# Routing tokens to experts a quarter at a time, during the attention

## The chip, the cores and the metric

The kernel runs on one core of one Trainium2 chip. The metric is the time of one launch on the device in microseconds. Arithmetic is float32, each product of the two networks made from three float32r products of operands split into an upper and a lower part. The core's engines are TensorE (PE), VectorE (DVE), ScalarE (ACT), GpSimd (POOL) and SyncE (SP), which only issues transfers here; they run their own instruction streams in order and meet through semaphores.

## The reference

Three stages, each on the result of the one before.

```python
# attention: q, k, v, alpha are [4, 8, 768, 48]
for t in range(S):
    state = alpha[:, :, t, :, None] * state + einsum('bhd,bhe->bhde', k[:, :, t], v[:, :, t])
    y[:, :, t] = einsum('bhd,bhde->bhe', q[:, :, t], state)
x = y.transpose(0, 2, 1, 3).reshape(3072, 384)

# mixture of 8 experts, one expert per token
logits = normalised(x) @ normalised(expert_emb).T / tau
expert = argmax(logits);  gate = softmax(logits)[expert]
x2[token] = gate * (relu(x[token] @ w1[expert]) @ w2[expert])     # 384 -> 1024 -> 384

# second network on all tokens, 384 -> 2048 -> 384
h = x2 @ w_in
out = where(h > 0, h, exp(min(h, 0)) - 1) @ w_out
```

## The kernel before

**Attention.** The 32 heads are worked in 16 pairs (`PAIRS`). A round `n` takes pair `n` through products and the pairs next to it through loads, transposes and writes; `ROUND_PE`, `ROUND_VE`, `ROUND_AC` and `ROUND_PO` write out the order of the steps of a round on each engine, with the lag of each step. Four pairs (`PPB`) make one of the four batches, 768 tokens in six tiles of 128 (`C`). The step `Yn` (L615) puts the attention's result, turned to tokens by channels, in `x_all`, which holds all 3072 tokens. `La` and `Lb` (L520) make router logits out of the same data, `LA` (L560) adds them up in `LR`; `SS` (L624) sums the squares of each token on ScalarE, one or two tiles a round. Sync loads `nat_*` and `vn` for the rounds ahead, one queue for all; in seven rounds it fills `sorted_x` in DRAM with zeros (L399), and in round 9 loads the raw weights of expert 0 (L781), while GpSimd loads their rounded upper part (L797) after that round.

**Router.** `ladder` is a list of instructions of which each waits for the one before on semaphore `s_c`; engines take theirs with `climb`. After the last pair it finds each token's expert (`onehot`), counts with two matmuls how many tokens of the same expert precede (L700, L701), and gives each token a row in `sorted_x`, where the experts follow one another, each rounded up to whole tiles of 128: 31 tiles (`TILES`). `scatter` on GpSimd then sends 24 tiles of rows there by indirect transfers (L763). `eid` says which expert a tile has. The rest of the ladder makes `gate`.

**Experts** (functions with `_d`). For each tile: row load `xd` from ScalarE's queue, four tiles ahead; transposes `XT`; split in `xdTh`, `xdTl`; `M1`, `Re` (relu), transposes `HT`, split `He`, `M2`, copy `Ye` to `yd`, stored in `sorted_y` from ScalarE's queue. PE's order in a tile is HT0, HT1, M1 of the next tile, XT of the one after, M2. GpSimd splits the weights of the experts ahead (L804); two experts fit in memory. Rounds of two tiles run in a hardware loop.

**Second network** (functions with `_e`). Six groups of four tiles. Per group: gather the tokens from `sorted_y` by `slot`, in token order (L972, GpSimd), multiply by the gate (L1077), transpose (L1017), split, then 16 blocks of `H` (L1034), the activation (`E`, `M`, `G`), split (`G` on ScalarE, `L` on DVE) and `O` (L1049), which adds up in four banks. Sync stores the outputs (L1127). `wi_h` and `wi_l` take the memory of the even experts' weights, `wo_h` and `wo_l` that of the odd ones, the last expert among them. Gathers of the first group and loads of `wo` wait on GpSimd for the last M2:

```python
            peD.wait(po, "M2", TILES - 1)
            tiles_of = [(TILES + 1) // 2, TILES // 2]
            for i in range(2):
                po.wait_ge(s_yd[i], 16 * tiles_of[i] + 16)
            for t in range(GT):
                gather(0, t)
            for i in range(2):
                po_upper(po, 1, i)
```

With the inputs used, the experts get 418, 365, 379, 426, 395, 371, 351 and 367 tokens: 27 tiles; the other four of the 31 are worked on with the last expert's weights and nobody reads their result.

## Time and profile before

| | |
|---|---|
| median of three runs | 984.71 us (981.94 to 986.24) |
| profiled execution | 987.5 us, span 985.5 us |
| mean granted clock of PE | 0.950 |
| busy: PE, DVE, ScalarE, GpSimd | 905.7, 429.2, 318.1, 229.0 us |
| moved by DMA | 114.88 MB |
| attention, from the start to the last LR add | 197.6 us |
| first expert matmul (M1) to last (M2) | 244.2 to 549.8 us |
| first matmul of the second network's O to the last copy | 573.8 to 981.6 us |

Times in the profile are microseconds from the start of the span. "Idle before" an instruction is the time that its engine sat waiting ahead of it, and the name behind the arrow is what ended the wait. A suffix q (SPq, ACTq) is an engine's queue or sequencer, where transfers are issued. Several like instructions in a row stand in one line with their count, and the length is that of all of them.

### The profile page before, as it was taken

What the parts mean: (1) busy time and instruction counts of PE and PEld (TensorE: products, weight loads), DVE (VectorE), ACT (ScalarE), POOL (GpSimd) and SP (SyncE); (2) the same over time, 40 slices, a digit from 0 to 9 for tenths busy, and PEclk for the clock granted to TensorE, in tenths of its full rate; (3) what the DMA queues carried; (4) which work ended last, traced back from release to release, by engine and by line L of the source; (5) the groups of instructions that cost most, each with busy time, mean ns of one, the idle gap of its engine ahead of it and who ended that gap; (6) DMA issues with size and microseconds to landing.
All of it is one profiled execution on the core that took longest, in us unless ns stands there. A gap on an engine that the chain in (4) does not pass through costs nothing. (4 is left out here: it accounts for less than half of the span.)

```text
span 985.5 us, 17050 instructions
## 1 busy us (share of the span) xinstructions
PE 905.7 (92%) x5813; PEld 801.8 (81%) x5814; DVE 429.2 (44%) x770; ACT 318.1 (32%) x665; POOL 229.0 (23%) x180
## 2 busy tenths in 40 slices
PE   7999989911999999999999489999999999999997
PEld 5888878700799999999998379999999999998996
DVE  6888875640122222222222164444544544544443
ACT  2444543520222222222222123333333332333322
POOL 2000100645515652464360371000010010000000
PEclk7999997955999999999999699999999999999999
DMA  7587894425639785768380361010000010000000
GB/s 157 109 201 191 200 317 95 126 103 200 209 112 292 239 253 179 253 182 278 82 254 17 95 190 36 1 44 22 32 24 8 32 32 0 32 0 1 33 1 32
DMA packets 153743, 114.88 MB, mean 117 GB/s; under 512 B 103642, under 2 KB 145250, under 8 KB 153698
## 3 DMA queue, kind: packets, MB, share of 16 engines
q1 hardware_dynamic: 124802, 61.17, 22.5%
q0 software_dynamic: 19968, 40.90, 13.9%
q10 hardware_dynamic: 8928, 12.19, 3.8%
q8 instruction: 30, 0.49, 0.2%
q14 instruction: 15, 0.12, 0.0%
HBM read 92.61 MB, written 21.63 MB: 116 GB/s over the span
## 5 line engine op out<-in xcount | busy, mean ns | idle before, releaser
L856 PE MATMUL bank<-WX,hdTh 128*128 x496 | 130.2, 343 | 2.0 <-DVE hdTl L921 2.0
L842 PE MATMUL bank<-WX,xdTh 128*128 x372 | 120.2, 405 | 2.2 <-DVEq L301 2.0
L1034 PE MATMUL bank<-xT_l,wi_h 128*128 128x512 f32 x288 | 114.5, 397 | 0.0
L1034 PE MATMUL bank<-xT_h,wi_l 128*128 128x512 f32 x288 | 114.4, 397 | 0.0
L1034 PE MATMUL bank<-xT_h,wi_h 128*128 128x512 f32 x288 | 113.4, 394 | 0.5 <-PEq L301 0.3
L804 POOL TENSOR_TENSOR WX<-raw_w,WX 128x3072 fp32r<-128x3072 f32 x16 | 110.2, 6891 | 8.3 <-DMA WX<-moe_w 8.1
L1088 ACT ACTIVATE g_h<-gg 128x512 fp32r<-128x512 f32 x96 | 60.7, 632 | 133.7 <-PE bank L1049 70.9
L1110 DVE TENSOR_SCALAR em<-ee 128x512 f32<-128x512 f32 x96 | 43.5, 453 | 130.6 <-ACT ee L1085 121.7
L1119 DVE TENSOR_TENSOR g_l<-gg,g_h 128x512 fp32r<-128x512 f32 x96 | 69.7, 726 | 65.0 <-ACT g_h L1088 64.1
L1085 ACT ACTIVATE ee<-bank 128x512 f32<-128x512 f32 x96 | 57.3, 597 | 122.4 <-PE bank L1034 122.4
L856 PEld LDWEIGHTS bank<-WX,hdTh 128*128 128x128 f32 x496 | 89.2, 190 | 2.4 <-issue 2.3
L1049 PE MATMUL bank<-wo_h,g_h 128*128 128x384 f32 x384 | 84.1, 340 | 3.7 <-DVEq L301 2.7
L856 PE MATMUL bank<-WX,hdTl 128*128 x248 | 84.0, 339 | 0.0
L1049 PE MATMUL bank<-wo_l,g_h 128*128 128x384 f32 x384 | 82.9, 337 | 0.0
L842 PEld LDWEIGHTS bank<-WX,xdTh 128*128 128x128 f32 x372 | 69.1, 193 | 16.0 <-issue 2.9
L1049 PE MATMUL bank<-wo_h,g_l 128*128 128x384 f32 x384 | 82.0, 334 | 0.0
L972 POOL DMA_INDIRECT xg<-sorted_y,slot x24 | 22.9, 954 | 242.4 <-ACT xs L1077 203.5
L1049 PEld LDWEIGHTS bank<-wo_h,g_h 128*128 128x128 f32 x384 | 68.7, 188 | 12.2 <-issue 3.1
L914 DVE TENSOR_TENSOR xdTl<-bank,xdTh 128x384 fp32r<-128x384 f32 x31 | 17.3, 558 | 136.7 <-ACT xdTh L896 106.0
L887 ACT ACTIVATE hdTh<-bank 128x512 fp32r<-128x512 f32 x62 | 33.7, 595 | 132.0 <-PE bank L865 132.0
L842 PE MATMUL bank<-WX,xdTl 128*128 x186 | 74.1, 399 | 0.0
L1115 DVE SCALAR_TENSOR_TENSOR gg<-bank,em 128x512 f32<-128x512 f32 x96 | 66.4, 692 | 10.0 <-DVE em L1110 1.9
(158 smaller groups left out, 1392.0 us busy)
## 6 DMA issues: line engine op xcount, KB each, us to landing
WX<-moe_w POOLq DMA_DIRECT2D x16, 1536.0 KB, 8.1
raw_w<-moe_w SPq DMA_DIRECT2D x16, 1536.0 KB, 7.0
xd<-sorted_x ACTq DMA_DIRECT2D x31, 192.0 KB, 2.5
sorted_y<-yd ACTq DMA_DIRECT2D x31, 192.0 KB, 2.6
nat_a<-alpha SPq DMA_DIRECT2D x32, 144.0 KB, 2.7
nat_k<-k SPq DMA_DIRECT2D x32, 144.0 KB, 3.6
nat_q<-q SPq DMA_DIRECT2D x32, 144.0 KB, 2.8
vn<-v SPq DMA_DIRECT2D x32, 144.0 KB, 3.0
```

The costliest lines, as they stand in the source:

```text
L804: po.tensor_tensor(lower[:, cols], raw[x][:, :], upper[:, cols].bitcast(F32), ALU.subtract).then_inc(s_w, 1)
L842: last = pe.matmul(bank[3 + f][:, :], xdT[1 - u][a][:, k * P:(k + 1) * P], WX[:, bass.ds(off + (b * WE + k * F + f * COLS), COLS)], start= ...
L856: last = pe.matmul(bank[5][:, 0:DM], hdT[a][:, k * P:(k + 1) * P], WX[:, bass.ds(off + (b * WE + KD * F + k * DM), DM)], start=(k == 0 and ...
L887: return ac.activation(hdT[0][:, i * COLS:(i + 1) * COLS], bank[1 + i][:, :], ACT.Copy)
L972: po.indirect_dma_start(out=xg[t][:, :], out_offset=None, in_=YS, in_offset=bass.IndirectOffsetOnAxis(ap=slot[:, GT * g + t:GT * g + t + 1 ...
L1034: last = pe.matmul(bank[4 + i % 2][:, :], a[:, k, w], b[:, k, :], start=(k == 0 and m == 0), stop=(k == KD - 1 and m == 2))
L1049: last = pe.matmul(bank[t][:, 0:DM], a[i % 2][:, t * P:(t + 1) * P], b[:, i, :], start=(i == 0 and m == 0), stop=(i == K2 - 1 and m == 2))
L1085: return ac.activation(ee[i % 2][:, :], bank[4 + i % 2][:, :], ACT.Exp)
L1088: return ac.activation(g_h[i % 2][:, :], gg[i % 2][:, :], ACT.Copy)
L1110: return ve.tensor_scalar(em[i % 2][:, :], ee[i % 2][:, :], 1.0, -1.0, ALU.min, ALU.add)
L1115: return ve.scalar_tensor_tensor(out=gg[i % 2][:, :], in0=bank[4 + i % 2][:, :], scalar=0.0, in1=em[i % 2][:, :], op0=ALU.max, op1=ALU.add)
L1119: return ve.tensor_tensor(g_l[i % 2][:, :], gg[i % 2][:, :], g_h[i % 2][:, :].bitcast(F32), ALU.subtract)
```

## The change

Routing is done a batch (a quarter) at a time, in the four rounds after the batch's last pair.

- *Regions.* `sorted_x` gets a region of 3200 rows for every expert, so that a token's row needs only the counts of the batches before (`seg`, carried on in `Rd`). Rows are 386 wide: 384 channels, gate, token number. There are no zero fills, but one store of 128 zero rows behind each expert's last token, and one at the end for the tiles that no expert has.
- *Router in the rounds.* `ROUTE_VE` gives DVE 6, 8, 9 and 3 small instructions in the four rounds, set between its attention steps; `CT` gives PE the two count matmuls; ScalarE gets `SS` (three in each of the first two rounds), `Gs` (Sqrt) and `Gq` (Exp); GpSimd `ID` (token numbers) and, a batch later, two scatters in each of three rounds. The last batch is routed after attention, and its six scatters stand at the end. `ROUNDS` ends three rounds later.
- *Buffers.* Three `xb` buffers of a batch take the place of `x_all`.
- *Expert 0.* Raw loads in rounds 4 and 7, upper parts after rounds 9 and 11. Its splits (`lower_part`) stand behind the last scatters.
- *Ladder.* 22 instructions work out, from the counts, each tile's first row (`row`), expert (`kth`), and first row of its result (`dst`).
- *Experts.* ScalarE waits for the whole ladder, all scatters and zero rows; row loads read their address from `row` by a register load, with five buffers `xd` instead of two; the copy to `yd` multiplies by the gate and takes the token number along; stores read `dst`. Results are packed one expert behind the other, so a store overwrites the rest of the tile before and waits for its store.
- *Second network.* It takes the rows of `sorted_y` as they lie: one plain load a group (`sp_tokens`, Sync), no gating; the outputs go to their tokens by indirect transfers from GpSimd. The first group's load waits only for the first 12 tiles, and its transposes and splits (`ffn_head`) are put into the last expert tile. Output stores leave Sync's queue.
- *Loops.* The hardware loops of both networks are unrolled.

```diff
+    XW = DM + 2
+    YW = DM + 1
+    REGION = N + P
+    XROWS = E * REGION
+    XR = 5
+    BATCHES = TT // C
...
+    XS = nc.dram_tensor("sorted_x", [XROWS + P, XW], F32, kind="Internal").ap()
+    YS = nc.dram_tensor("sorted_y", [N + P, YW], F32, kind="Internal").ap()
...
+        ROUTE_VE = (("Rl", "Rx", "Rm", "Rc", "Rb", "Ro"), ("Rt", "Rs", "Rn", "Rw", "Rp", "Rr", "Ri", "Rd"),
+                    ("Nb", "Nc", "Nd", "Ne", "Nf", "Ng", "Nl", "Nx", "Nk"), ("Ns", "Na", "Nr"))
...
+        def steps_po(n):
+            b, r = batch_of(n)
+            out_ = steps_of(ROUND_PO, n)
+            if r == 0:
+                out_.append(("ID", b))
+            if b == BATCHES - 1 and r == PPB - 1:
+                out_ += [("SC", j) for j in range(TT - C, TT)]
+            if b and r < 3:
+                at_ = [i for i, x in enumerate(out_) if x[0] == "Gm"]
+                at_ = at_[0] + 1 if at_ else 0
+                out_[at_:at_] = [("SC", (b - 1) * C + r * 2 + i) for i in range(2)]
+            return out_
...
-                if 2 <= n < 2 + CLEARS:
-                    clear(n - 2)
-                if n == 2 + CLEARS:
-                    for x in range(2):
-                        raw_load(sp, 0, x)
+                if n == 2:
+                    sp.dma_start(XS[XROWS:XROWS + P, :], zero_row[:, :]).then_inc(s_zero, 16)
+                if n in (4, 7):
+                    raw_load(sp, 0, (n - 4) // 3)
...
+                if kind == "CT":
+                    veA.wait(pe, "Ro", n)
+                    for x, lhsT in enumerate((before, ones)):
+                        last = pe.matmul(bank[6][:, CT_AT + x * C * E:CT_AT + (x + 1) * C * E], lhsT[:, :], flat(onehot),
+                                         start=True, stop=True, skip_group_check=True)
+                    return last
...
+                if name == "SC":
+                    b, c = divmod(n, C)
+                    acA.wait(po, "Yn1", b * PPB + PPB - 1)
+                    veA.wait(po, "Ri", b)
+                    veA.wait(po, "Nr", b)
+                    poA.wait(po, "ID", b)
+                    return po.indirect_dma_start(out=XS, out_offset=bass.IndirectOffsetOnAxis(ap=slot[:, n:n + 1], axis=0),
+                                                 in_=xb[b % 3][:, c, :], in_offset=None)
...
+                if n in (9, 11):
+                    upper_load(po, 0, (n - 9) // 2)
...
+            def store(t):
+                veD.wait(ac, "Ye", t)
+                if t:
+                    ac.wait_ge(s_yd[(t - 1) % 2], 16 * ((t - 1) // 2 + 1))
+                to = ac.value_load(dst[0:1, t:t + 1], min_val=0, max_val=N)
+                ac.dma_start(YS[bass.ds(to, P), :], yd[t % 2][:, :]).then_inc(s_yd[t % 2], 16)
...
+                        x = (n + 4) % XR
+                        at_ = ac.value_load(row[0:1, n + 4:n + 5], min_val=0, max_val=XROWS)
+                        ac.dma_start(xd[x][:, :], XS[bass.ds(at_, P), :]).then_inc(s_xd[x], 16)
...
+            ac.wait_ge(s_c, len(ladder))
+            for b in range(BATCHES):
+                ac.wait_ge(s_scat[b], 16 * C)
+            ac.wait_ge(s_zero, 16 * E + 16)
+            return one_by_one(ac, acD, emit, -4), store
...
-                ve.wait_ge(s_yd[u], (n - u) * 8 + 16)
-                return ve.tensor_copy(yd[u][:, :], bank[5][:, 0:DM])
-
-            rounds_d(ve, veD, emit)
+                if n >= 2:
+                    ve.wait_ge(s_yd[u], n // 2 * 16)
+                x = xd[n % XR]
+                ve.tensor_copy(yd[u][:, DM:YW], x[:, DM + 1:XW])
+                return ve.tensor_scalar(yd[u][:, 0:DM], bank[5][:, 0:DM], x[:, DM:DM + 1], None, ALU.mult)
...
+        def sp_tokens(sp, g):
+            stored = min(GT * (g + 1) + E, TILES)
+            for i in range(2):
+                sp.wait_ge(s_yd[i], 16 * ((stored + 1 - i) // 2))
+            if g:
+                peE.wait(sp, f"T{KD - 1}", g - 2)
+                sp.wait_ge(s_id, g)
+            sp.dma_start(xg[:, :, :], YS[g * GT * P:(g + 1) * GT * P, :].rearrange("(t p) d -> p t d", p=P)).then_inc(s_g, 16)
...
+            token_ids(0)
             peD.wait(po, "M2", TILES - 1)
-            tiles_of = [(TILES + 1) // 2, TILES // 2]
-            for i in range(2):
-                po.wait_ge(s_yd[i], 16 * tiles_of[i] + 16)
-            for t in range(GT):
-                gather(0, t)
             for i in range(2):
                 po_upper(po, 1, i)
             for i in range(PARTS):
                 po_lower(po, 1, i)
                 if i + 2 < PARTS:
                     po_upper(po, 1, i + 2)
+            token_ids(1)
+            for g in range(GROUPS):
+                for t in range(GT):
+                    (acE if t % 2 else veE).wait(po, f"O{t}", g + 1)
+                    po.wait_ge(s_id, g + 1)
+                    po.indirect_dma_start(out=out, out_offset=bass.IndirectOffsetOnAxis(ap=idi[:, GT * g + t:GT * g + t + 1], axis=0),
+                                          in_=of[t][:, :], in_offset=None).then_inc(s_out[t], 16)
+                if g + 2 < GROUPS:
+                    token_ids(g + 2)
...
+            sp.wait_ge(s_c, n_zoff)
+            for e in range(E):
+                at_ = sp.value_load(zoff[0:1, e:e + 1], min_val=0, max_val=XROWS - P)
+                sp.dma_start(XS[bass.ds(at_, P), :], zero_row[:, :]).then_inc(s_zero, 16)
             sp_experts(sp)
+            sp_tokens(sp, 0)
             sp_ffn(sp)
-            sp_e(sp)
+            for g in range(1, GROUPS):
+                sp_tokens(sp, g)
...
-            scatter(po)
-            po.wait_ge(s_scat, 16 * TT)
...
+            e = pe_e(pe)
+            d = pe_d(pe, lambda: e(-1, 0))
+            for n in range(-4, TILES):
+                d(n, n % 2)
+            rounds_e(e)
```

## Rows read from the trace of the kernel before

**Rows 1.** The page, slices of 24.6 us: busy tenths of PE, granted clock.

```profile
PE   7999989911999999999999489999999999999997
...
PEclk7999997955999999999999699999999999999999
```

**Rows 2.** Timeline of GpSimd in attention: start, length, instruction, idle before and releaser.

```profile
141.77 0.67 POOL L634 COPY a<-al 128x6 f32<-128x6 f32 x1 [6.72 <-ACT al L601]
...
163.11 0.19 POOL L634 COPY a<-al 128x6 f32<-128x6 f32 x1 [17.59 <-ACT al L601]
```

**Rows 3.** Timeline of PE, the wait in attention.

```profile
145.67 0.90 PE L449 MATMUL bank<-ident,nat_k 128*128 128x128 f32 x3 [3.17 <-DMA nat_k<-k]
```

**Rows 4.** Timeline of Sync's DMA queue in attention.

```profile
113.63 0.55 SPq L399 DMA_DIRECT2D sorted_x<-zero_row  x1
...
125.44 5.72 SPq L781 DMA_DIRECT2D raw_w<-moe_w  x2
131.20 8.91 SPq L383 DMA_DIRECT2D nat_k<-k  x2
```

**Rows 5.** Timelines between attention and experts: DVE, GpSimd, ScalarE, PE.

```profile
197.35 0.21 DVE L560 TENSOR_TENSOR LR<-bank,LR 128x48 f32<-128x48 f32 x1 [4.20 <-PE bank L520]
...
206.56 1.30 POOL L763 DMA_INDIRECT sorted_x<-x_all,slot  x1 [14.33 <-DVE end_i L725]
...
236.00 0.96 POOL L763 DMA_INDIRECT sorted_x<-x_all,slot  x1 [0.30 <-issue]
...
198.78 0.41 ACT L615 ACTIVATE x_all<-bank 128x288 f32<-128x288 f32 x1 [0.64 <-PE bank L513]
...
238.74 3.94 ACTq L891 DMA_DIRECT2D xd<-sorted_x  x3
...
244.24 1.22 PE L842 MATMUL bank<-WX,xdTh 128*128 x2 [2.03 <-DVEq L301]
```

**Rows 6.** Timeline of PE between the two networks.

```profile
543.75 0.61 PE L856 MATMUL bank<-WX,hdTh 128*128 x2 [2.04 <-DVE hdTl L921]
...
549.45 0.34 PE L856 MATMUL bank<-WX,hdTl 128*128 x1
...
573.76 0.94 PE L1049 MATMUL bank<-wo_h,g_h 128*128 128x384 f32 x4 [2.67 <-DVEq L301]
...
578.00 0.87 PE L1049 MATMUL bank<-wo_h,g_h 128*128 128x384 f32 x4
```

**Rows 7.** Timeline of Sync's DMA queue, the last stores.

```profile
981.08 2.38 SPq L1127 DMA_DIRECT2D out<-of  x4
```

**Rows 8.** Timeline of DVE: an attention round, a ladder instruction.

```profile
116.09 0.21 DVE L558 COPY LR<-bank 128x48 f32<-128x48 f32 x1 [1.18 <-PE bank L520]
...
121.59 1.02 DVE L582 TENSOR_TENSOR qh<-bank,inv 128x384 f32<-128x384 f32 x2
...
203.46 0.17 DVE L712 CAST nt_f<-nt_i 128x8 f32<-128x8 int32 x1
```

**Rows 9.** Timeline of PE, the next round's first matmuls.

```profile
123.38 0.83 PE L471 MATMUL bank<-qh,kh 48*128 48x128 f32 x10
```

**Rows 10.** Groups of instructions: busy us, mean ns, idle before.

```profile
L804 POOL TENSOR_TENSOR WX<-raw_w,WX 128x3072 fp32r<-128x3072 f32 x16 | 110.2, 6891 | 8.3 <-DMA WX<-moe_w 8.1
...
L959 POOL TENSOR_TENSOR wo_l<-raw_o,wo_h 128x768 fp32r<-128x768 f32 x8 | 14.9, 1867 | 6.5 <-DMA wo_h<-moe_w_out 6.2
...
L745 ACT ACT_TABLE_LOAD x1 | 1.3, 1283 | 0.0
```

**Rows 11.** Timeline of ScalarE at the end of a round with two squares.

```profile
122.58 0.52 ACT L624 ACTIVATE sq<-x_all 128x384 f32<-128x384 f32 x1
...
123.49 0.49 ACT L611 ACTIVATE yts<-bank 128x384 f32<-128x384 f32 x1 [0.30 <-PE bank L501]
```

**Rows 12.** Line 820, register loads of PE: ns min/median/max, first and last start.

```profile
L820 PEldq TENSOR_LOAD <-eid x62: 297/304/589, 242.6 to 540.8; - x62
```

**Rows 13.** DMA issues by line: KB each, median us to landing.

```profile
wo_h<-moe_w_out POOLq DMA_DIRECT2D x8, 384.0 KB, 4.3
```

More of the change, by code:

```diff
@@ L220, in build @@
         s_c = sem("s_c")
-        s_scat = sem("s_scat")
+        s_scat = [sem(f"s_scat{b}") for b in range(BATCHES)]
         s_raw = [sem(f"s_raw{x}") for x in "12"]
@@ L224, in build @@
         s_w = sem("s_w")
-        s_xd = [sem(f"s_xd{i}") for i in range(2)]
+        s_xd = [sem(f"s_xd{i}") for i in range(XR)]
         s_yd = [sem(f"s_yd{i}") for i in range(2)]
@@ new lines, in steps_pe, with steps_ve @@
+        def steps_pe(n):
+            b, r = batch_of(n)
+            out_ = steps_of(ROUND_PE, n)
+            if r == 1:
+                out_.insert(len(out_) and [x for x, _ in out_].index("Lb") + 1, ("CT", b))
+            return out_
+        def steps_ve(n):
+            b, r = batch_of(n)
+            mine, route, out_ = steps_of(ROUND_VE, n), [(x, b) for x in ROUTE_VE[r]] if r is not None else [], []
+            for i, x in enumerate(mine):
+                out_.append(x)
+                if route and x[0] not in ("G", "M0") and (i >= 2 or r > 1):
+                    out_.append(route.pop(0))
+            return out_ + route
@@ L289, in build, with one_by_one @@
                     + ["X0", "X1", f"M{last}", f"G{last}", "X2", f"L{last}"], 2)
-        def rounds(eng, steps, emit, ahead, lo, hi, end, unroll):
-            assert (hi - lo) % unroll == 0
+        def one_by_one(eng, steps, emit, ahead):
             idle = [steps.k * (steps.lead + ahead)]
@@ L317, in rounds @@
                 idle[0] = 0
-            for n in range(ahead, lo):
-                one(n, n % unroll)
-            with eng.Fori(0, (hi - lo) // unroll) as it:
-                for u in range(unroll):
-                    one(it * unroll + (lo + u), (lo + u) % unroll)
-            for n in range(hi, end):
-                one(n, n % unroll)
+            return one
         def known(n, test):
@@ L756, in climb @@
                     make(eng).then_inc(s_c, 1)
-        def scatter(po):
-            po.wait_ge(s_c, n_slot)
-            po.wait_ge(s_zero, 16 * (PAIRS // 2 - 1))
-            acA.wait(po, "Yn1", PAIRS - 1)
-            for j in range(TT):
-                po.indirect_dma_start(out=XS, out_offset=bass.IndirectOffsetOnAxis(ap=slot[:, j:j + 1], axis=0),
-                                      in_=x_all[:, j * DM:(j + 1) * DM], in_offset=None).then_inc(s_scat, 16)
-        def rounds_d(eng, steps, emit):
-            hi = (TILES - 4) // 2 * 2
-            rounds(eng, steps, emit, -4, 2, hi, TILES, 2)
         def tile_ok(n):
@@ L960, in po_lower, with rounds_e @@
                              ffn_part(UPPER[x], x, i).bitcast(F32), ALU.subtract).then_inc(SPLIT[x], 1)
-        def rounds_e(eng, steps, emit):
-            rounds(eng, steps, emit, -1, 1, GROUPS - 1, GROUPS + 1, 1)
+        def rounds_e(one):
+            for n in range(GROUPS + 1):
+                one(n, 0)
         def group_ok(n):
@@ L1051, in emit @@
                 return last
[L1053 removed]
+            return one_by_one(pe, peE, emit, -1)
         def output(eng, copy, t, n):
@@ L1168, in _ @@
             climb(ve, "vector", n_emb, len(ladder))
-            ve_d(ve)
-            ve_e(ve)
+            e = ve_e(ve)
+            d = ve_d(ve, lambda: e(-1, 0))
+            for n in range(-4, TILES):
+                d(n, n % 2)
+            rounds_e(e)
         @block.tensor
```

486 lines of the change are left out of this document (280 added, 206 removed).

## Prediction

> **What bounds the kernel now.** I read the page's slices first, then each engine's timeline where they show TensorE (PE) idle or its clock low. PE is over 90% busy at nearly full clock almost throughout [rows 1]. Four places are not PE-bound. (a) Slices 5 to 6, inside attention: GpSimd's copy, one a round, waits 6.72 us in an ordinary round of 10.48 us and once 17.59 us, so that round lost 10.87 us [rows 2]. PE waited 3.17 us for a load of k [rows 3] and then ran on at 1.2 instead of 2.4 GHz (the dip in the clock row). Sync's queue shows why: the raw loads of expert 0 took 5.72 us to issue and the k loads behind them 8.91 us [rows 4], while GpSimd's queue carried expert 0's other 3 MB. (b) From the last LR add to the first expert matmul, 197.35 to 244.24 us [rows 5]: the router is a ladder on VectorE (DVE), then 24 scatters go out one after the other, 206.56 to 236.96. (c) Between the networks: the last M2 matmul ends at 549.79 us, the first O matmul starts at 573.76, 23.97 us later [rows 6], for the last store, gathers, gating, transposes and the start of wo. (d) The end: four stores issued in 2.38 us from 981.08 [rows 7], in a span of 985.5.
>
> **The change against these four.**
>
> *Attention, the stall.* The zero fills (some 6 MB) go, and each load of expert 0 moves to a round of its own (4 and 7 on Sync, after 9 and 11 on GpSimd). The last fill, 1344 KB at 113.63 us, about one such load, issued in 0.55 us and led to no wait of PE [rows 4]; so I take the stall as gone: -10.9. Bounds: -10.9 and 0.
>
> *Attention, VectorE.* 26 small instructions a quarter (6, 8, 9 and 3 in four rounds); three quarters lie in attention rounds, 78 instructions. One of 48 columns takes 0.21 us, one of 8 columns 0.17, 0.205 from start to start [rows 8]. At 0.2 that is 1.2, 1.6, 1.8, 0.6 us a round. DVE waits 1.18 us a round for the L matmuls, and Qh0 (the first half of a pair of 1.02 us from 121.59) ends some 1.2 us before A0 uses it at 123.38 [rows 8, 9]. So 1.6 and 1.8 overrun by 0.4 and 0.6, the others by nothing; some is caught up later: 0.7 a quarter, +2.0. Bounds: 0 (all in idle time), and 78 x 0.21 = 16 less the slack of nine rounds (10.8) = 5.
>
> *Attention, ScalarE.* Three squares in each of two rounds, Sqrt in the second, Exp in the third. Sqrt and Exp each reload the table, 1283 ns [rows 10]. In a round with two squares (start to start some 0.65 us) ScalarE was left 0.30 us before yts [rows 11]. A third square, a table and the root (0.22) come to 2.15, so yts is 1.85 us late; some 0.85 of it goes into ScalarE's next idle gap, KT1 waits 1.0. The first quarter finds Sqrt loaded: 2 x 1.0 = +2.0. Bounds: 0 and 3 x 1.85 = 5.5. The load ahead of Exp runs beside the wait for its input and fits in a round without squares.
> The Trainium skill (ScalarE: Activation LUTs, What ACT_TABLE_LOAD costs) adds a drain of about 1380 ns to each switch. The row shows no idle time before the load [rows 10]. By the page the two rounds and the root at the end would cost some 4 us more, near 947; I go by the row.
>
> *Attention, the rest.* Count matmuls of 48 columns, four passes at some 0.06 us, three quarters: +0.75. Splitting expert 0's weights moves behind attention, where it can no longer slow DVE: up to -0.5, taken as 0. The scatters of three quarters, two a round, 2.5 us, fit into GpSimd's wait of 6.7 us [rows 2]: 0; without that wait they would delay the next gam by as much, up to 2.5 us in nine rounds, which I exclude since the wait is there in each. Attention: -10.9 + 2.0 + 2.0 + 0.75 = -6.1.
>
> *From attention to the experts*, counted from the last LR add (197.35 = 0). Six router instructions, 0.25 each: 1.7; counts and the copy back to 2.6. ScalarE copies the last rows until 1.84 [rows 5], then six squares (3.9), table and Sqrt (1.5): 7.25. Nine DVE instructions: 9.4; Exp and three more: 10.5. Six scatters at 1.265 (23 steps from 206.56 to 236.00 were 29.4 [rows 5], 1.28 each): issued by 18.2, landed by 19.9. Beside it 22 ladder instructions of 0.2 to 0.45 end at about 17. Sync stores eight zero rows, each behind a register load, 0.30 and 0.15 for the address work [rows 12], 0.55 to issue [rows 4]: 1.0 each, 8.2, and 2 to land: 21. ScalarE waits for all of it and reads its register (0.45); from its first row load to M1 it takes 244.24 - 238.74 = 5.5 [rows 5]. M1 starts at 27.0; it was 46.9: -19.9. GpSimd splits w1 after the scatters, 18.2 + 6.9 [rows 10] = 25.1, in time; w2 by 32, asked for at 43; expert 1 by 56, asked for at about 67 (expert 0 fills four tiles of 9.5 us). Bounds: M1 at 24 (zero rows wholly beside the scatters, nothing else late), and at 33 (zero rows twice as dear): -22.9 and -13.9.
> The Trainium skill (DMA: Bandwidth & Descriptors, Latency and other measured facts) gives a register load a floor of about 600 ns. The rows have 0.30. By 600 the zero rows would end 2.4 us later and M1 start at 29.4.
>
> *Inside the experts.* PE paces them and its work stays. ScalarE gets a register load before each store, 0.45 us; the split hidden tiles are ready about 1.8 us before M2 asks for them, so it is hidden. With that cover gone it would cost 31 x 0.45 = 14 us. Rows grow by eight bytes and are loaded four tiles ahead; the gate rides on the copy to yd that is made anyway. 0.
>
> *Between the networks.* The first group's transposes move ahead of the last M2, into PE's wait of 2.04 us there [rows 6]; the short stretch of low clock that followed may go: -1.0, bounds -2 and 0. Then H0 follows M2 at once. The first O needs L0: two H of 2.1 us (H and O together repeat in 4.24 [rows 6]) and the wait of 2.67 that stood between H1 and O: 6.9. And it needs wo, whose memory holds the last expert until then: 0.1, 4.3 to land [rows 13], 1.87 for the split [rows 10], up to 0.7 of interference: 7.0. Against 23.97: -17.0. Bounds: 6.3 and 9.5, so -17.7 and -14.5.
>
> *Second network.* Gathers and ScalarE's gating go; PE is full there [rows 1] and covers them. Output stores become scatters, with the ids converted on the idle GpSimd: 0 until the last group.
>
> *The end.* Four scatters at 1.28 from 981.0 are issued by about 985.1; the last lands some 2.7 after its start (236.00 to 238.74 [rows 5]), at 987.6. Against 985.5, with the block's end, +2.3. Bounds +1.5 and +4.
>
> **Sum.** -6.1 - 19.9 - 1.0 - 17.0 + 2.3 = -41.7 us. The profiled run took 987.5 (span 985.5), 2.8 above the median of the three timed runs, 984.7; the difference should carry over: 943.0.
>
> **Rivals.**
> *The stall stays.* Scatters now share the queues with the same loads, and one load of 1.5 MB is twice an ordinary fill. Against: no two large loads go together now. +10.9: 954. Chance 0.15.
> *New waits drop PE's clock in attention.* The wait of 3.17 us made a loss of 10.87, so 7.7 came from the clock [rows 2, 3]. A wait of a microsecond behind the root might do the same. Against: PE's wait of 2.67 us before the first O was followed by matmuls at full pace [rows 6]. One or two such: 951 to 959. Chance 0.13.
> *The seams give only part.* Something in the long list that the experts wait for is late, or wo is: the high bounds of both, +6.0 and +2.5: 951 to 952. Chance 0.09.
> *A queue undoes it.* The moved transposes or scatters end up behind something that comes as late as before: 17 to 20 us given back, 960 to 963. Chance 0.03.
> *VectorE becomes the bound, and the kernel slower.* Each of the 78 instructions waits for its predecessor's semaphore in an in-order queue. At c us each attention grows by 78c - 10.8; the other terms are -43.7, so it decides at c = 0.70. At 0.9 the kernel would take 984.7 + 15.7 = 1000. Against: 0.205 from start to start in just such a ladder [rows 8]. Chance 0.02.
> The forecast itself: 0.58.
>
> **Numbers.** The forecast's own range is 936 to 951, from its terms' bounds, which will hardly all fall on one side. The range of 935 to 960 takes in the stall, the clock and the partial seams. A measurement of this kernel tells 0.5%, about 5 us, from no change. Faster by more: 0.96; within: 0.01; slower: 0.03 (VectorE, and what I have not seen).
>
> **What would show it.** No attention round above 12 us; rounds with a root about 1 us longer; the last LR add near 191.2; M1 27 us behind it; H0 straight behind the last M2 and less than 3 us of wait before the first O; four scatters at the end. I am wrong if PE waits for nat loads or has a low clock in slices 2 to 6, if M1 waits for split weights, or if a new wait stands in each tile or group.

## The result and the profile of the changed kernel

The changed kernel takes 959.33 us (median of 4 runs, 958.14 to 960.36), the kernel before 985.48 us on the same chip (4 runs, 981.94 to 990.21): ratio 0.9731, 95% interval 0.9687 to 0.9776. The profiled run took 958.14 us with a span of 956.4, against 987.5 and 985.5. The forecast was 943.0: right in sign, but 16.3 us below the median. The median lies 0.7 us inside the range of 935 to 960, which had been widened for the rivals, and outside the forecast's own 936 to 951. Between the two profiles 41.7 us were promised and 29.1 measured. The rest of the 16.3 is that the forecast took 2.8 us off, as the profiled execution before the change lay that much above its median, and that the one after it lies 1.2 us below.

The profiles, cut at the same six events, say where the 12.6 us between 41.7 and 29.1 are missing. "Again" is a second profile of the same changed kernel, taken with the last experiments.

| stretch | before | after | again | after - before | forecast |
|---|---|---|---|---|---|
| start to last LR add | 197.35 | 192.18 | 192.46 | -5.2 | -6.1 |
| to the experts' first matmul | 46.89 | 28.98 | 29.02 | -17.9 | -19.9 |
| to the end of the last M2 matmul | 305.55 | 309.87 | 309.24 | +4.3 | -1.0 |
| to the first O matmul | 23.97 | 7.25 | 7.13 | -16.7 | -17.0 |
| to the end of the last copy to of | 407.80 | 408.28 | 408.27 | +0.5 | 0 |
| to the end of the span | 3.94 | 9.84 | 9.88 | +5.9 | +2.3 |
| span | 985.5 | 956.4 | 956.0 | -29.1 | -41.7 |

The page of the changed kernel, slices of 23.9 us (for before: [rows 1]).

```profile
PE   7999999806999999999999899999999999999994
...
PEclk9999999957999999999999999999999999999998
```

The 7 in the seventh digit of before's clock, where the stall was, is a 9. Of the first seam, digits 9 and 10 of PE, 0 and 6 are left in place of 1 and 1; of the second, digit 23, an 8 in place of a 4. GpSimd's timeline in attention, the copies that mark the rounds (start, length, instruction, idle before; for before: [rows 2]):

```profile
107.88 1.19 POOL L797 COPY a<-al 128x6 f32<-128x6 f32 x1 [4.10 <-ACT al L755]
...
118.74 1.27 POOL L797 COPY a<-al 128x6 f32<-128x6 f32 x1 [4.15 <-ACT al L755]
...
131.35 0.19 POOL L797 COPY a<-al 128x6 f32<-128x6 f32 x1 [5.76 <-ACT al L755]
...
141.83 0.67 POOL L797 COPY a<-al 128x6 f32<-128x6 f32 x1 [7.21 <-ACT al L755]
...
152.32 1.18 POOL L797 COPY a<-al 128x6 f32<-128x6 f32 x1 [4.22 <-ACT al L755]
```

The round of 21.34 us is gone (141.83 to 152.32 is 10.49), and one of 12.61 is new, behind 118.74. PE and ScalarE there (two timelines of one profile; for ScalarE before: [rows 11]):

```profile
113.45 0.40 PE L568 MATMUL bank<-onehot,before 128*128 128x48 f32 x2
113.69 0.39 PE L568 MATMUL bank<-onehot,ones 128*128 128x48 f32 x2
...
124.11 0.44 PE L508 MATMUL bank<-ident,kh 128*128 128x128 f32 x2 [0.49 <-ACT ktsb L751]
...
125.50 1.17 PE L519 MATMUL bank<-qh,kh 48*128 48x128 f32 x12
126.60 1.31 PE L532 MATMUL bank<-vn,ktsb 128*64 128x48 f32 x20
...
121.59 0.19 ACT L739 ACTIVATION_READ_ACCUMULATOR sq<-xb 128x1 f32 x1
121.80 1.28 ACT L743 ACT_TABLE_LOAD   x1
123.09 0.21 ACT L743 ACTIVATE root_s<-ss 128x6 f32<-128x6 f32 x1
123.20 0.47 ACT L765 ACTIVATE yts<-bank 128x384 f32<-128x384 f32 x1
```

PE waits 0.49 us for ktsb, and two microseconds later twenty matmuls that take 0.79 us in other rounds take 1.31: the granted clock is 1.00 to 126 us, 0.52 from 126 to 128, 0.63 from 128 to 130 and 1.00 again behind. The engine ran at 1.2 in place of 2.4 GHz for most of these 4 us. In the second profile, "again", PE waits just as long, and its clock stays at 1.00:

```profile
127.31 0.44 PE L508 MATMUL bank<-ident,kh 128*128 128x128 f32 x2 [0.49 <-ACT ktsb L751]
...
129.57 0.79 PE L532 MATMUL bank<-vn,ktsb 128*64 128x48 f32 x20
```

Its round takes 11.14 us in place of 12.61. So the wait is there in both executions and the low clock in one of them.

The seam into the experts, timelines of the changed kernel (Sync, GpSimd, ScalarE's queue, PE; for before: [rows 5]):

```profile
203.67 9.87 SPq L1270 DMA_DIRECT2D sorted_x<-zero_row  x8
...
209.69 0.97 POOL L792 DMA_INDIRECT sorted_x<-xb,slot  x1 [0.30 <-issue]
210.69 13.29 POOL L922 TENSOR_TENSOR WX<-raw_w,WX 128x3072 fp32r<-128x3072 f32 x2
216.19 3.05 ACTq L1017 DMA_DIRECT2D xd<-sorted_x  x3
...
221.16 1.22 PE L963 MATMUL bank<-WX,xdTh 128*128 x2 [1.59 <-DVEq L346]
```

The zero rows are last, as forecast, but they start 1.36 us apart and not 1.0 (the line's 9.87 us leave out the first one's register load, which starts at 202.73). Between the networks and at the end (PE, then DVE and GpSimd; for before: [rows 6, 7]):

```profile
530.70 0.33 PE L977 MATMUL bank<-WX,hdTl 128*128 x1
...
538.28 0.95 PE L1197 MATMUL bank<-wo_h,g_h 128*128 128x384 f32 x4 [2.51 <-DVEq L346]
539.05 1.45 PE L1197 MATMUL bank<-wo_l,g_h 128*128 128x384 f32 x4
...
946.00 0.56 DVE L1209 COPY of<-bank 128x384 f32<-128x384 f32 x1 [0.21 <-DVEq L346]
...
949.92 0.96 POOL L1138 DMA_INDIRECT out<-of,idi  x1 [0.30 <-issue]
```

Behind the wait of 2.51 us four matmuls of O take 1.45 us; at full clock four take 0.87 [rows 6]. The granted clock is 0.50 from 540 to 542 us. Behind the like wait of 2.67 us before the change it was 1.00 from 573 to 578.

### The profile page after: what moved, and what is told of

Its sections match the earlier page's. It is cut to its first block and busy times, and to the rows that moved or that the text cites. A ratio compares the mean times of both kernels' runs of the same rounds, so it can differ in the third digit from the quotient of the medians.

```text
span 956.4 us, 16270 instructions
## 1 busy us (share of the span) xinstructions
PE 898.6 (94%) x5825; PEld 794.1 (83%) x5825; DVE 440.5 (46%) x889; ACT 318.0 (33%) x653; POOL 236.4 (25%) x197
## 5 line engine op out<-in xcount | busy, mean ns | idle before, releaser
L1138 POOL DMA_INDIRECT out<-of,idi x24 | 23.8, 993 | 365.2 <-DVE of L1209 298.3
L1249 DVE TENSOR_SCALAR em<-ee 128x512 f32<-128x512 f32 x96 | 46.8, 487 | 134.5 <-ACT ee L1227 130.6
L1197 PEld LDWEIGHTS bank<-wo_h,g_l 128*128 128x128 f32 x384 | 68.6, 189 | 0.0
```

The source lines that it names most:

```text
L1138: po.indirect_dma_start(out=out, out_offset=bass.IndirectOffsetOnAxis(ap=idi[:, GT * g + t:GT * g + t + 1], axis=0), in_=of[t][:, :], in_o ...
L1197: last = pe.matmul(bank[t][:, 0:DM], a[i % 2][:, t * P:(t + 1) * P], b[:, i, :], start=(i == 0 and m == 0), stop=(i == K2 - 1 and m == 2))
L1249: return ve.tensor_scalar(em[i % 2][:, :], ee[i % 2][:, :], 1.0, -1.0, ALU.min, ALU.add)
```

## Experiments

Two theories of the missing 12.6 us stood against each other. The first: new costs, each in one place, that the forecast put at nothing or too low (the experts' tiles, the end, the zero rows, ScalarE's squares, the scatters). The second: one common cause, above all that tiles and groups are now written out one by one, where a hardware loop ran before, so that every stage is a little slower. The profiles of the experiments are one run each; times of 954 to 960 that are compared are such single runs, and what is concluded rests on the stretches, which the two profiles of the changed kernel give within 0.7 us of each other. In attention that agreement hides two differences of some 3 us that cancel (last section).

### The experts' tiles: four kernels

The tile period (start of one xd transpose to the next, median over the stage) rose from 9.52 to 9.65 us; over the stage that makes some 4 of the 4.3 us. One tile's M1 matmuls of before and of after, PE's timeline:

```profile
303.95 0.39 PE L842 MATMUL bank<-WX,xdTl 128*128 x1
...
304.64 0.40 PE L842 MATMUL bank<-WX,xdTl 128*128 x1
```

```profile
301.57 0.39 PE L963 MATMUL bank<-WX,xdTl 128*128 x1
...
302.27 0.39 PE L963 MATMUL bank<-WX,xdTl 128*128 x1
```

Three matmuls take 0.69 us before and 0.70 after. Nothing waits; the same matmuls are a little further apart. The change also moved the buffers: before it, the expert weights WX and xdT, the split rows that M1 loads as weights, started at a multiple of 64 bytes in each partition; after it both start 32 bytes past one.

*unrolled*: the kernel before, without its hardware loop.

```diff
-            with eng.Fori(0, (hi - lo) // unroll) as it:
-                for u in range(unroll):
-                    one(it * unroll + (lo + u), (lo + u) % unroll)
+            for n in range(lo, hi):
+                one(n, n % unroll)
```

> The kernel before, with the tiles and the groups written out one by one on PE, ScalarE and VectorE in place of the hardware loop over them; memory and the order of steps unchanged. If code written out makes the expert tiles slower, the period rises from 9.53 us to about 9.66 and the experts' 305.6 us to about 310. If the start of the weights does, the period stays at 9.53 us; the time stays near 987.

*aligned*: the changed kernel with WX moved by 32 bytes.

```diff
         WE = KD * F + KF * DM
+        at("shift", [P, 8])
         raw = [at("raw_w1", [P, KD * F]), at("raw_w2", [P, KF * DM])]
```

> The changed kernel with 32 unused bytes per partition ahead of the raw weights, so that the weights start at a multiple of 64 bytes again, as they did before the change. Nothing else differs. If the start of the weights makes the expert tiles slower, the tile period falls from 9.66 us to about 9.53, M1's matmuls from 0.233 us apart to 0.230, and the whole by about 4 us (958 to 954). If it is the code written out tile by tile, which took the place of a hardware loop, the period stays at 9.66 and the time at 958.

*xdt_aligned*: the changed kernel with xdT moved instead.

```diff
-... (XR, XW), (4, KD * P)))
+... (XR, XW), (4, KD * P))) + 64
...
+        at("shift", [P, 8], where=d_at)
         xdT = [[at(f"xdT{x}{i}", [P, KD * P], F32R, where=d_at) for x in "hl"] for i in range(2)]
```

> The changed kernel with one block of buffers moved by 64 bytes and 32 unused bytes inside it, so that xdT, the split transposed rows that PE loads as weights for M1, starts at a multiple of 64 bytes again, as before the change; it now starts 32 bytes past one. Neither the place of the expert weights nor code written out made the difference. If xdT's place does, M1's groups of three matmuls fall from 0.70 us apart to 0.685, the tile period from 9.65 to about 9.53 us, the experts' stage by 3 to 4 us (309.9 to about 306). If not, the period stays at 9.65.

*combo*: both, and three edits of the next sections.

> The changed kernel with five edits together: both the expert weights and xdT at multiples of 64 bytes, the third quarter's scatters behind attention, the zero rows' offsets early, and the last wait on Sync. M1's groups of three stay 0.70 us apart when either is moved alone (in aligned and in xdt_aligned). If M1 wants both at a multiple of 64, they come to 0.685 and the tile period to 9.50 to 9.53 from 9.65; if M1's pitch has another cause, the period stays at 9.57 and 0.70. The last LR add then stands near 189 after a start like that of the changed kernel, the first expert matmul 27 to 27.5 us behind it. If the edits add up, the time falls by some 10 us, to 947 to 949, and to 950 to 952 where the low clock at the start lasts longer.

Measured, from PE's timelines (three matmuls: mean distance between those that load the lower part; the kernel before took 990.93 us beside unrolled and aligned, 980.98 and 990.18 beside xdt_aligned and combo):

| kernel | tile period | three of M1 | three of M2 | run |
|---|---|---|---|---|
| before | 9.52 | 0.686 | 0.524 | 987.5 |
| unrolled | 9.52 | 0.688 | 0.524 | 992.50 |
| changed | 9.65 | 0.700 | 0.530 | 958.14 |
| aligned | 9.62 | 0.698 | 0.528 | 956.58 |
| xdt_aligned | 9.56 | 0.699 | 0.520 | 954.14 |
| combo | 9.48 to 9.59, mean 9.53 | 0.686 | 0.526 | 950.79 |

Code written out costs nothing in a tile: that theory falls. (The whole of unrolled took 1.6 us more than the kernel before beside it, one execution of each, where executions of the kernel before differ by up to 8 us.) The place of the buffers costs all of it, but neither of my two guesses alone: WX gives back 0.03 us a tile, the move of xdT's block 0.09, both together 0.12 and so the period of before. The expert stage of xdt_aligned takes 306.6 us in place of 309.9. What rule the chip follows is not settled. It is not simply the 32 bytes: the second network's weights wi and wo lie where WX lay and moved with it, and from the first O to the last copy it took 406.65 us in aligned, with them at multiples of 64, and 406.58 in xdt_aligned, with them 32 bytes past. xdt_aligned mended M2, which I had not aimed at (hd and its split parts moved by 64 bytes with the block), and left M1; only both moves together mended M1. In combo the period runs through a pattern of five tiles, as many as there are xd buffers, of which every second starts 32 bytes past a multiple of 64. The distance of one group of three in it, PE's timeline of combo:

```profile
308.92 0.40 PE L968 MATMUL bank<-WX,xdTl 128*128 x1
...
309.61 0.39 PE L968 MATMUL bank<-WX,xdTl 128*128 x1
```

### Attention: where the loads stand

*loads_together*: the changed kernel with expert 0's loads where they were before it.

```diff
-                if n in (4, 7):
-                    raw_load(sp, 0, (n - 4) // 3)
+                if n == 9:
+                    for x in range(2):
+                        raw_load(sp, 0, x)
...
-                if n in (9, 11):
-                    upper_load(po, 0, (n - 9) // 2)
+                if n == 2 + PAIRS // 2 - 1:
+                    for x in range(2):
+                        upper_load(po, 0, x)
```

> The changed kernel with expert 0's four loads put back where they were: both raw ones in round 9 on Sync, both upper ones in round 9 on GpSimd; the zero fills stay gone. If two large loads on each of two queues at once made the stall, it comes back: PE waits about 3 us for k, one round takes about 21 us in place of 10.5, and the time rises by about 10 us to 968. If the fills' traffic had a part in it, the stall stays away or is half as long: 958 to 963.

It took 965.02 us, the last LR add came at 199.68. Its Sync queue and PE's wait:

```profile
121.80 6.71 SPq L901 DMA_DIRECT2D raw_w<-moe_w  x2
128.55 10.70 SPq L440 DMA_DIRECT2D nat_k<-k  x2
```

```profile
144.90 0.55 PE L498 MATMUL bank<-ident,nat_k 128*128 128x128 f32 x3 [2.35 <-DMA nat_k<-k]
```

The stall is back as it was ([rows 3, 4]: 5.72, 8.91 and a wait of 3.17), without any zero fill: one round of 19.14 us and all of it 6.9 us longer. So the four large loads at once, two on each of two queues, are enough to make it; which queue's pair does it was not separated. Whether the fills made it dearer in the kernel before (10.87 us there in that round, 8.66 here) stays open.

### Attention: ScalarE's squares

*squares*: in the three quarters that are routed inside attention, four of the six squares move into places where ScalarE was idle; only table load and root stay at the end of the second round.

```diff
-            if r in (0, 1):
+            if r in (0, 1) and b == BATCHES - 1:
                 out_ += [("SS", b * C + r * (C // 2) + i) for i in range(C // 2)]
+            elif r == 0:
+                out_ += [("SS", b * C + i) for i in range(2)]
+            elif r == 1:
+                for i, name in enumerate(("Kt1", "Yn0", "Yn1", "Yn1")):
+                    at_ = [x for x, _ in out_].index(name)
+                    out_.insert(at_, ("SS", b * C + 2 + i))
```

> The changed kernel, but in the three quarters whose routing lies inside attention ScalarE's six squares no longer stand three and three at the end of two rounds: two stand there in the first round, one ahead of KT1's copy in the second, one ahead of the first copy of rows, two ahead of the second, all in places where ScalarE was idle for 0.7 to 1.7 us. Only the table load and the root stay at the end of the second round. If the queue behind squares and table load made PE wait and its clock fall, the long rounds (12.6 us from 118.7, and the one near 163) fall to 10.5 and the first rounds of each quarter from 10.86 to 10.5: -4 to -5.5 us. If the table load alone does it, the long rounds stay above 12 us.

It took 954.51 us, 3.6 less than the changed kernel's profiled execution; 4 to 5.5 were expected. GpSimd's copies in the same place:

```profile
119.05 1.27 POOL L803 COPY a<-al 128x6 f32<-128x6 f32 x1 [4.38 <-ACT al L761]
...
129.53 1.19 POOL L803 COPY a<-al 128x6 f32<-128x6 f32 x1 [3.63 <-ACT al L761]
```

The 12.61 are 10.48 again, PE's wait of 0.49 us is gone, and the last LR add comes at 188.31, 3.9 us earlier. The table load is still made, at the same place: it is the queue of squares, load and root together that reaches PE.

How much that is worth depends on the execution. Ten profiles (the changed kernel's two, and all the experiments that leave the squares in place) have two such waits each, of 0.48 or 0.49 us. Behind twelve of these twenty the clock fell, and behind eight it did not: the first long round takes 11.13 or 11.14 us in three profiles, 12.61 or 12.62 in four, 13.61 to 13.90 in three. In squares and best, without the waits, it takes 10.48 and 10.49, and no low clock stands there or behind the second root. By again, in which neither wait is followed by low clock, the two waits cost some 1.3 us; the rest of the 3.9 is low clock. Why it falls behind one wait and not behind the same wait in the next execution stays open.

The round before did not come down to 10.48 (11.08 in squares, 10.86 in the changed kernel). The count matmuls (CT) stand in it, from 113.45 to 113.92 us without a wait around them, and this is what they cost, 0.38 us and not 0.25.

### The end of attention: the third quarter's scatters

The last pair's steps came late in a way that nothing before showed. ScalarE, PE, DVE and GpSimd of the changed kernel:

```profile
186.41 0.86 PE L551 MATMUL bank<-qh,std 48*48 48x128 f32 x12
...
187.54 0.97 POOL L792 DMA_INDIRECT sorted_x<-xb,slot  x1 [0.30 <-issue]
...
189.31 0.49 ACT L765 ACTIVATE yts<-bank 128x384 f32<-128x384 f32 x1 [3.39 <-PE bank L576]
189.85 0.83 PE L576 MATMUL bank<-enT,yts 128*128 128x8 f32 x6 [1.82 <-ACT yts L765]
190.10 0.97 POOL L792 DMA_INDIRECT sorted_x<-xb,slot  x1 [0.30 <-issue]
190.54 0.55 PE L563 MATMUL bank<-ident,yts 128*128 128x128 f32 x3
192.18 0.21 DVE L703 TENSOR_TENSOR LR<-bank,LR 128x48 f32<-128x48 f32 x1 [7.74 <-PE bank L563]
```

The matmuls for yts end at 187.27, and ScalarE starts 2.04 us later. GpSimd has no step of attention left that would hold its queue, so six scatters go out in a row, from 183.63 to 191.07.

*late_scatters*:

```diff
-                    acA.wait(po, "Yn1", b * PPB + PPB - 1)
+                    acA.wait(po, "Yn1", PAIRS - 1 if b == BATCHES - 2 else b * PPB + PPB - 1)
```

> The changed kernel, but the six scatters of the third quarter wait until ScalarE has copied the last pair's rows, so they go out behind attention and not at 183.6 to 191.1 us beside its last matmuls. If those scatters hold up the signals between engines, the lags at the end of attention go (yts started 2.0 us after its matmuls ended, LR 1.1, xb 1.6): last LR add about 188.5 to 189.5 in place of 192.2, all of the time about 3 us less, since six scatters still fit ahead of the last six. If the lags come from something else (code loading, the clock), the last LR add stays within 0.5 us of 192.2 and nothing is gained.

The same steps in it:

```profile
186.88 0.86 PE L551 MATMUL bank<-qh,std 48*48 48x128 f32 x12
187.66 1.77 PE L576 MATMUL bank<-enT,yts 128*128 128x8 f32 x12
187.78 0.49 ACT L765 ACTIVATE yts<-bank 128x384 f32<-128x384 f32 x1 [1.40 <-PE bank L551]
...
189.47 0.21 DVE L703 TENSOR_TENSOR LR<-bank,LR 128x48 f32<-128x48 f32 x1 [4.39 <-PE bank L576]
```

yts starts 0.04 us after its matmuls end. The last LR add comes 2.7 us earlier although the rounds before it ran 0.6 us later, so the six scatters cost 3.3 us there (from the last of GpSimd's copies to the last LR add best, which has them moved too, takes 3.4 us less than squares, which has not); the first expert matmul comes 1.6 us earlier, the run took 955.82. The scatters are shown to be the cause. How they hold up signals between other engines is not.

### Into the experts: the zero rows

*early_zeros*: their offsets are copied by a step right behind Rd.

```diff
+            if b == BATCHES - 1 and r == 1:
+                route.append(("Rz", b))
...
-            sp.wait_ge(s_c, n_zoff)
+            veA.wait(sp, "Rz", BATCHES - 1)
```

> The changed kernel, with the offsets of the eight zero rows copied right behind the step that ends the last quarter's routing, not behind its gates, so that Sync stores the zero rows while the gates are worked out. If the zero rows are what the experts wait for last, the wait ends with the last scatter's landing instead: scatters issued to 210.7, landed about 212.5, first matmul of the experts near 217.5 to 218 in place of 221.2, -3 to -3.5 us. If the scatters or the split of the first weights were as late, it gains under 1 us.

Sync, GpSimd and ScalarE's queue in it:

```profile
201.20 8.28 SPq L1273 DMA_DIRECT2D sorted_x<-zero_row  x8
...
213.06 0.97 POOL L797 DMA_INDIRECT sorted_x<-xb,slot  x1 [0.30 <-issue]
...
216.86 3.04 ACTq L1020 DMA_DIRECT2D xd<-sorted_x  x3
```

The zero rows are out at 209.48, before the scatters; the load of x now waits for the last scatter. From the last LR add to the experts it takes 26.42 us in place of 28.98. That is 2.6 us less, where 3 to 3.5 were expected. The run took 959.40 all the same, because attention itself ended 3.3 us later, by low clock at its start and behind the second root (last section). The seam says what the edit is worth, the run does not.

### The end: two kernels

*sync_waits* moves the four last waits from GpSimd to Sync; *plain_out* stores the outputs with Sync and waits for them there, as the kernel before did, and leaves the scatter by token number out.

```diff
-            for t in range(GT):
-                po.wait_ge(s_out[t], 16 * GROUPS)
...
+            for t in range(GT):
+                sp.wait_ge(s_out[t], 16 * GROUPS)
```

> The changed kernel, but Sync and not GpSimd waits at the end for the last four scatters. From the last copy of outputs to the end of the span it takes 9.8 us, of which the four scatters' issue takes 4.8 and the last one's landing some 1.6 more; some 3.9 are unaccounted for. If GpSimd is slow to see the end of its own transfers, the span ends 2 to 3 us earlier (about 954). If the data itself lands late, nothing changes (956 to 957).

```diff
-                    po.indirect_dma_start(out=out, out_offset=..., in_=of[t][:, :], in_offset=None)
...
+                    row0 = (g * GT + t) * P
+                    sp.dma_start(out[row0:row0 + P, :], of[t][:, :]).then_inc(s_out[t], 16)
```

> The changed kernel with plain stores from Sync in place of the scatters of the second network, so that the outputs stay in expert order (the scatter by token number is left out). If the scatters alone make the end dearer, the last copy to the end takes about 4 us again, as before the change, in place of 9.8: 952 to 953. The second network's groups stay at 68.1 us if the scatters cost nothing while PE works; if they fall, the scatters cost the difference in each group.

sync_waits took 959.64 us (its attention was late too), with a span of 957.9; plain_out 951.24, with a span of 949.5. The last scatter of the one, the stores of the other:

```profile
953.29 0.96 POOL L1138 DMA_INDIRECT out<-of,idi  x1 [0.31 <-issue]
```

```profile
945.56 1.80 SPq L1273 DMA_DIRECT2D out<-of  x4
```

From the last scatter's start to the end of the span it is 6.48 us in the changed kernel (949.92 to 956.4) and 4.61 with Sync waiting. The eight profiles with GpSimd's wait give 6.48 to 6.53, the three with Sync's 4.60 to 4.65, so 1.9 us come from GpSimd's waiting; whether it sees the end later or takes longer from there to the program's end is not shown. With plain stores the whole end takes 3.25 us (946.25 to 949.5) in place of 9.84. From the first O to the last copy (each time with the low clock behind the first O) plain_out needs 408.3 us, the changed kernel 408.28: the scatters cost nothing while PE works.

### All together

*best*: the squares, the late scatters, the early zero rows, Sync's last wait, and every buffer at a multiple of 64 bytes (sizes are rounded to 64 in place of 32). *again*: the changed kernel, on the same chip.

> All that helped, in one kernel: every buffer at a multiple of 64 bytes (the five xd buffers too, of which every second one was not), the third quarter's scatters behind attention, the zero rows' offsets early, the last wait on Sync, ScalarE's squares moved into its idle places. If every buffer of the experts' stage counts, the tile period falls to 9.50 to 9.52 us without the pattern of five seen in combo. Against the changed kernel: experts -4, squares -3.6, scatters and zero rows -4.5, end -1.7: about 945, ratio to the kernel before 0.958 to 0.962. If the edits only trade places, 949 or more.

> The changed kernel itself once more, on the same chip as best, for a direct comparison: 958 to 960 us, ratio to the kernel before 0.970 to 0.977; best should be 12 to 15 us below it. In the profile the second stretch of low clock at the start (16 to 25 us) is either there, with all of attention 3 us later, or not; either answer says how much of the difference to the kernel before is that.

best took 945.21 us (median of 6, 942.11 to 946.54), ratio to before 0.9581 (0.9545 to 0.9616); again 958.07 (957.42 to 960.84), 0.9725 (0.9690 to 0.9760). best beats both kernels, the changed one by 12.9 us. Its profile against that of again: -6.9 to the last LR add (2.8 of it because best's start was not slowed as again's was), -1.7 in the seam, -0.2 in the experts, -0.4 in the second seam, -1.9 at the end. The experts' part of the expectation was missed: the period is 9.56, not 9.50 to 9.52, so "every buffer at a multiple of 64" is not the rule either, and the stage's first tiles took back the rest. Its first matmul starts while GpSimd still splits expert 0, and behind a wait PE's clock is low for a tile:

```profile
204.78 13.33 POOL L931 TENSOR_TENSOR WX<-raw_w,WX 128x3072 fp32r<-128x3072 f32 x2
```

```profile
223.44 1.94 PE L995 MATMUL bank<-ident,hd 128*128 128x128 f32 x8 [2.52 <-DVEq L354]
```

## Why the prediction was right, and too hopeful

The signs of being wrong that the forecast set itself are met in part: an attention round took over 12 us, and PE's clock was low at 126 to 130 us, in slice 6, though the slice's digit is still a 9. The rival of new waits that drop the clock came true beside the forecast, and the range held by 0.7 us.

*The stall: right.* -10.9 was forecast, the round gives -10.85, and loads_together brings most of the stall back (8.66 us) by undoing one of the two things that the forecast named, the places of the loads, with the zero fills still gone.

*VectorE in attention: mis-sized, +2.0 forecast, 0 measured.* Of the four rounds shown, those from 131.35 and 141.83, with three and six routing instructions, take 10.48 and 10.49 us. The nine stand in the long round, which takes 10.48 us in squares with the same nine, and the eight in the round of the count matmuls, which explain its 10.86. They fit into idle time, the lower bound. In single rounds of sync_waits and best PE did wait some 0.2 us for a routing copy.

*ScalarE in attention: mis-sized, +2.0 forecast, +3.9 by squares.* The wait of PE was overrated (0.49 us, not 1.0; the two cost 1.3 us in again); what it set off in the first profile was not counted: the low clock. I had named this as a rival and spoken against it with PE's wait of 2.67 us before the first O, after which the clock stayed high. One such wait in one execution did not bear that: waits of 0.49 us were followed by low clock in nine of ten profiles, and the like wait before the first O by low clock in the changed kernel itself. By the rule of the Trainium skill that was weighed (ScalarE: Activation LUTs, What ACT_TABLE_LOAD costs), a switch also costs a drain; the trace does not agree: the load starts at 121.80, 0.02 us after the accumulator read before it ends, and the root starts 0.01 us after the load.

*Count matmuls: +0.75 forecast, +1.1 measured* (three rounds of 10.86).

*The scatters of three quarters: wrong, 0 forecast, +3.3 by late_scatters.* The cover that I named, GpSimd's wait of 6.7 us in each round, does hold for two quarters (4.1 to 5.8 us of it are left beside two scatters). The third quarter's scatters stand in rounds in which GpSimd has no other step, so they ran one after the other beside the last pair's work, and cost it not GpSimd's time but late signals.

*Not forecast: -2.8.* The changed kernel's first profile has a shorter stretch of low clock at the start, its rounds begin 2.8 us earlier than before's. With that the terms add up: -10.9 + 3.9 + 1.1 + 3.3 - 2.8 = -5.4, measured -5.2. In again the start is as late as before's, and the clock does not fall behind the roots instead: -10.9 + 1.3 + 1.1 + 3.3 and 0.4 for the start = -4.8, measured -4.9.

*Into the experts: right in kind, +2.0 short.* The zero rows are last. The first began 10.55 us behind the last LR add, near the forecast's 10.8; the eight took 10.8 us from the first register load to the last issue and not 8.2; landing and ScalarE's register load took 2.65 and not 2.45; the way from the first row load to M1 5.0 and not 5.5. The register load in it has a median of 0.37 us, so the 600 ns of the Trainium skill (DMA: Bandwidth & Descriptors, Latency and other measured facts) is not what made the rows dear, though its sum of 29.4 lies nearer to the 28.98 measured.

*Inside the experts: wrong, -1.0 forecast, +4.3 measured.* This is the largest miss. "PE paces them and its work stays" was true of waits and instructions, and PE's matmuls took longer: 0.13 us a tile, by the place of the buffers. The moved transposes did what was forecast in kind: the wait before the last M2 fell from 2.04 to 1.22 us and the low clock behind it went. They gave some 0.4 us and not 1.0: from the first lower-part matmul of the fourth-last M2 to the end it takes 32.09 us in place of 32.13, with three tiles 0.13 longer. The first two tiles took the rest, 0.9 us more than before in this profile and 0.2 in again; why is open.

*Between the networks: right*, -16.7 against -17.0; H0 follows M2 at once and PE waits 2.51 us before the first O.

*Second network: 0 forecast, +0.5 measured, by two terms that nearly cancel.* The low clock behind the first O costs some 1.7 us: without it, in aligned and xdt_aligned, the stretch takes 406.6 us in place of 408.3. The other -1.2 against the kernel before, which had no low clock there, stays open.

*The end: mis-sized, +2.3 forecast, +5.9 measured.* The issue of four scatters in a row was in the forecast and came out (the last one starts 3.4 us behind the last copy). What stands behind that start was taken as 2.9 us, 2.7 for landing and 0.2 for the block's end, and takes 6.48: 1.9 of the missing 3.6 are GpSimd's wait, the other 1.7 stay open.

The missed terms on one side (experts 5.3, end 3.6, zero rows 2.0, scatters 3.3, squares 1.9, small ones 1.1) are only partly met by those on the other (VectorE 2.0, the start 2.8): 12.4 of 12.6.

## What to carry to other kernels

When a change allocates or resizes buffers, compare where the operands of the hot matmuls start before and after, and their distance in the trace: the new places cost 4 us here with no wait to be seen anywhere. A low clock that one profile shows behind a short wait, or does not, proves little either way: take a second profile before you price it. Cover that you name for work on a helper engine must be looked up in each round in which it runs, the last ones above all, where the engine's usual waits have gone. A kernel's end is a chain of its own: count issue, landing and which engine waits.

## What the runs showed of the hardware

- The same matmuls with the same waits repeat every 0.700 or 0.686 us (three of M1) by the place of WX and xdT, and 0.520 to 0.530 (three of M2). Which residues are good stays open: best, with all buffers at multiples of 64 bytes, has 9.56 us a tile, combo 9.53, before 9.52.
- Six scatters in a row on GpSimd went with signals from PE to ScalarE and DVE that came 1.1 to 2.0 us late, and without them the lags were gone; of the rounds with two scatters none was longer for it.
- The program ended 1.9 us later with GpSimd waiting for its last scatters than with Sync (6.48 to 6.53 us against 4.60 to 4.65 from the last scatter's start).
- A wait of PE of 0.48 or 0.49 us was followed by low clock twelve times of twenty in ten profiles. One of 2.67 us before the first O was not in the kernel before; one of 2.51 was in the changed kernel, and in aligned one of 2.41 was not.
- One kernel's profiles differ at the start. From 16 to 20 us, this is again (columns: stretch, length, busy us and count of PE, PEld, DVE, ACT, POOL, granted clock, DMA share, GB/s) and then the changed kernel's first profile:

```profile
16.00:20.00 4.00, 3.86 (x22) 2.79 (x20) 4.00 (x7) 0.49 (x1) 0.20 (x1) 0.50 0.83 164
```

```profile
16.00:20.00 4.00, 2.96 (x26) 1.99 (x26) 3.90 (x7) 0.88 (x2) 0.38 (x3) 0.90 0.86 168
```

  Attention's rounds begin 3.2 us later in again, but the clock does not fall behind its two roots (the first long round has 11.14 us in place of 12.61), and at the last LR add 0.3 us of it are left. In early_zeros and sync_waits, which start as late and in which the clock falls behind one root and stays low longer, 3.3 and 3.6 were left. So one profile of attention says little of 3 us.
